# Two weight tiles of a token-mixing and MoE kernel, placed 64 bytes off multiples of 128 bytes

## What was changed

The first weight tile begins at byte 1216 of each partition in place of 1152 (a multiple of 128). `wo` follows `w7` directly and moves by 64 bytes as well. `xp` is rounded up to a multiple of 128, so it and all that lies behind it move by 128 bytes. The q and k tiles and the other early tiles that share the space of `w7` and `wo` move by 64 bytes with them.

```diff
         LINE = 512
         ROW = LINE * 4
-        W7 = 1152
+        W7 = 1152 + 64
         UNIT7 = 2 * 7 * P * 4
         WO = after(W7, 12 * UNIT7)
-        XP = after(WO, 16 * 2 * C * 4)
+        XP = after(WO, 16 * 2 * C * 4, 128)
         RAW = after(XP, 11 * 2 * LINE * 4)
```

## The program it belongs to

```python
qn = q / (np.linalg.norm(q, axis=1, keepdims=True) + 1e-06)
kn = k / (np.linalg.norm(k, axis=1, keepdims=True) + 1e-06)
s = kn.transpose(0, 2, 1) @ qn / tau
a = softmax(s)                      # over the last axis, with 1e-9 in the sum
x = v @ a                           # (2 x 6016) x 256
h = x @ w_in                        # 256 x 2048
x = (h - np.tanh(h)) @ w_out        # 2048 x 256
out = (sigmoid(x @ w_gate) * (x @ w_val)) @ w2_out   # 256 x 1536, 1536 x 256
```

## Where the time went without the edit

| what | value |
|---|---|
| median of 3 runs | 2175.64 us (2173.88 to 2175.86) |
| the profiled execution's own time | 2175.89 us |
| its span in the profile | 2173.8 us |
| granted TensorE clock, mean | 0.996 |
| TensorE matmul busy | 2157.6 us (99%) |
| TensorE weight load busy | 1811.4 us (83%) |
| VectorE, ScalarE, GpSimd busy | 1411.9, 1301.8, 319.9 us |
| DMA | 93.55 MB, mean 43 GB/s |

### One profiled run, no edit

The page is one execution under the profiler, slowest core; times in us unless marked ns, Lnnn a source line. Parts: engine busy times, 40 slices in busy tenths (PEclk is TensorE's granted clock), DMA queues, the critical chain, the costliest instruction groups (busy, mean ns, idle before and its releaser), DMA issues.

```text
span 2173.8 us, 27824 instructions
## 1 busy us (share of the span) xinstructions
PE 2157.6 (99%) x9653; PEld 1811.4 (83%) x9653; DVE 1411.9 (65%) x2143; ACT 1301.8 (60%) x2202; POOL 319.9 (15%) x473
## 2 busy tenths in 40 slices
PE   9999999999999999999999999999999999999999
PEld 8788888888888888888888888888888888888887
DVE  5676666667766665666656777777776666666654
ACT  4676666566665564555557666666676545555554
POOL 0442121211670000000044000000067000000000
PEclk9899999999999999999999999999999999999999
DMA  9101212112120010110111101101112101011000
GB/s 312 41 20 58 68 39 68 46 60 72 40 67 32 7 39 0 40 38 1 62 39 53 38 1 39 39 1 38 58 41 66 38 0 39 1 39 38 1 20 19
DMA packets 58844, 93.55 MB, mean 43 GB/s; under 512 B 4432, under 2 KB 36432, under 8 KB 58704
## 3 DMA queue, kind: packets, MB, share of 16 engines
q1 hardware_dynamic: 58704, 91.77, 12.6%
HBM read 67.11 MB, written 24.64 MB: 42 GB/s over the span
## 4 chain that ended last, share of the span: by engine, by line
PE 97%; DMA 1%; POOL 1%; ACT 1%; DVE 0%; issue 0%; SPq 0%; ACTq 0%; DVEq 0%
PE ring L347 51%; PE acc L347 41%; PE acc L541 2%; PE ring L541 2%; PE ring L607 1%; DMA raw<-x_kept 1%; PE acc L607 0%; PE acc L565 0%; DMA qk_raw<-k 0%; POOL w L499 0%; POOL wo L507 0%; ACT out_sb L981 0%; DVE work L1210 0%; ACT w L825 0%; POOL w_raw L488 0%
## 5 line engine op out<-in xcount | busy, mean ns | idle before, releaser
L347 PE MATMUL ring<-xp,w 128*128 128x512 f32 (+1 forms) x5040 | 1273.3, 387 | 2.8 <-DVE work L1210 2.7
L347 PEld LDWEIGHTS ring<-xp,w 128*128 128x128 f32 x5040 | 945.0, 188 | 185.1 <-DVE work L1210 4.6
L347 PE MATMUL acc<-gp,wo 128*128 128x512 f32 (+1 forms) x4032 | 1033.5, 386 | 1.5 <-ACT out_sb L981 0.7
L347 PEld LDWEIGHTS acc<-gp,wo 128*128 128x128 f32 x4032 | 755.9, 188 | 147.8 <-issue 1.5
L1210 DVE TENSOR_TENSOR work<-ring,work 128x512 f32<-128x512 f32 (+1 forms) x240 | 163.2, 680 | 251.7 <-PE ring L347 250.8
L959 ACT ACTIVATE gp<-work 128x512 fp32r<-128x512 f32 (+1 forms) x144 | 89.7, 623 | 322.4 <-DVE work L1236 322.4
L1202 DVE TENSOR_TENSOR ring<-ring,work 128x512 f32<-128x512 f32 (+1 forms) x240 | 165.1, 688 | 164.3 <-PE ring L347 162.8
L1256 DVE TENSOR_TENSOR gp<-work,gp 128x512 fp32r<-128x512 f32 (+1 forms) x240 | 169.5, 706 | 101.5 <-ACT gp L959 91.6
L1261 DVE TENSOR_TENSOR gp<-work,gp 128x512 fp32r<-128x512 f32 (+1 forms) x240 | 164.8, 687 | 102.7 <-ACT gp L967 102.7
L890 ACT ACTIVATE work<-ring 128x512 f32<-128x512 f32 (+1 forms) x240 | 141.1, 588 | 108.2 <-PE ring L347 108.2
L884 ACT ACTIVATE ring<-ring 128x512 f32<-128x512 f32 (+1 forms) x240 | 137.5, 573 | 17.8 <-PE ring L347 1.4
(11 more groups left out here) (102 smaller groups left out, 1594.4 us busy)
## 6 DMA issues: line engine op xcount, KB each, us to landing
raw<-v_t SPq DMA_DIRECT2D x16, 512.0 KB, 5.2
x_kept<-out_sb SPq DMA_DIRECT2D x16, 512.0 KB, 3.0
raw<-x_kept SPq DMA_DIRECT2D x16, 512.0 KB, 5.0
out_t<-out_sb SPq DMA_DIRECT2D x16, 512.0 KB, 2.9
wo_raw<-w_out SPq DMA_DIRECT2D x28, 256.0 KB, 3.0
qk_raw<-q SPq DMA_DIRECT2D x24, 256.0 KB, 2.6
qk_raw<-k SPq DMA_DIRECT2D x24, 256.0 KB, 3.0
qk_raw<-q SPq DMA_DIRECT2D x15, 384.0 KB, 3.7
```

What stands on the lines that cost most here:

```text
L347: ins = nc.tensor.matmul(out, w[c][a], x[c][d], start=first and n == 0, stop=last and n == len(terms) - 1, skip_group_check=True)
```

## On the chip

The kernel now needs 0.91% more time.

| | before | after |
|---|---|---|
| median | 2174.76 us (2173.33 to 2175.86, 4 runs) | 2194.89 us (2193.21 to 2196.48, 4 runs) |
| ratio | 1 | 1.0091, 95% interval 1.0079 to 1.0104 |
| the profiled execution's time, its span | 2175.89, 2173.8 us | 2193.21, 2191.1 us |
| granted TensorE clock | 0.996 | 0.996 |
| VectorE, ScalarE busy | 1411.9, 1301.8 us | 1418.2, 1306.4 us |

A forecast was written before the change was run, and what follows sets the result against it. TensorE's matmul stream, busy 99% of the span, was taken to set the time. With the longer fetch inside the slack, the terms summed to zero: 2176 us predicted, range 2166 to 2206 us.

The forecast's parts named there:

- the likeliest case: Weight loads: the longer fetch stays inside the 38.7 ns of slack, pace stays 226.7 ns; within 0.2%: chance 0.48.
- The step that failed: Between 188 ns weight loads under matmuls 226.7 ns apart: 38.7 ns of slack could hide a longer fetch, costing zero.
- The slower rivals: Weight loads: fifth line adds 3.3 ns each, 30 us; or whole load scales to 235 ns, 75 us; slower: 0.35.
- The faster rival: Weight changes: the 13.4 ns is a read collision the shift partly undoes; 1 ns each is 9 us; faster: 0.17.
- The early stretch: First 40 us, DMA-bound: q and k tiles share the shifted space; even 2% there is under 1 us.

## Looking back

### Why the prediction held its range and missed the likeliest case

The forecast was no change, 2176 us, in a range of 2166 to 2206 us, with a chance of 0.48 for a time within 0.2% and of 0.35 for a slower one; the time was 2194.9 us, 0.91% slower. That it lies in the range is in part luck: the upper end came from a rival whose mechanism the runs refute, and other shifts of the same kind took 2217.2 and 2224.1 us, outside it.

**The cause.** The position of the weight rows against the streamed rows costs the time; the alignment of either to 128 bytes by itself cost nothing where it was tried. The change moved the weights by 64 bytes and the streamed tiles by 128 and so put the weights 64 bytes below the streams, modulo 256; before they were level. From then on the 6048 matmuls of 512 columns started 229.0 in place of 226.8 ns apart, and the 3024 of 480 columns 218.3 in place of 216.7 ns (means over the trace); this adds up to 17.3 us. In the kernel, with all tiles 64 bytes off multiples of 128 together, the time was 2176.0 us against 2176.1 us (ratio 0.9999, 0.9991 to 1.0008). With all of them on multiples of 128, but the streams moved by 128, it was 2217.2 us (+41.1). Five versions and the change fit one table. The distances from one start to the next, at 512 columns, are taken in the kernel and in a sweep of TensorE alone (84 matmuls with their loads at each offset, nothing else running):

| weights minus streams, modulo 256 | kernel, time against before | kernel, ns | sweep, ns |
|---|---|---|---|
| 0 (before; all moved by 64) | 0, -0.1 us | 226.8 | 226.7 |
| 192 (the change; weights down 64; streams up 64) | +20.1, +17.9, +17.0 us | 229.0 | 228.9 |
| 160 (weights up 32, streams up 128) | +49.2 us | 233.4 | 233.5 |
| 128 (streams up 128) | +41.1 us | 233.1 | 232.4 |

The two tiles add up by it too. With w7 alone 64 bytes below its streams and wo level, 5040/9072 of 20.1 us are 11.2 us, and 12.1 us were measured. With wo alone 64 bytes off and the streams moved by 128, w7 stands at 128 and wo at 192: 5040/9072 of 41.1 us and 4032/9072 of 20.1 us are 31.8 us, and 32.0 us were measured. The times add up; the distances by tile do so less exactly (at 512 columns 230.4 ns after a matmul fed by wo, against 229.0 with both tiles at 192).

**What bounds the kernel.** The prediction said that TensorE's pace is all that matters, because its waits are a few microseconds. That was right: the distances between matmul starts account for all 17.3 us by which the spans of the two profiled executions differ (the medians differ by 20.1 us), 13.0 us in the matmuls of 512 columns and 4.3 us in those of 480.

**The step that failed.** A weight load lasts 188 ns and the matmuls start 226.7 ns apart, so the prediction saw 38.7 ns of slack between loads. The likeliest case was that a longer weight fetch would stay inside it and cost nothing. The loads were not longer at all (188 ns median in both kernels), and yet the distances grew from 226.7 to 229.0 ns. This slack did not protect the stream that flows beside the loads. The duration in the profile hid it: the record of a load does not show what it does to the matmul. The prediction also put the move of the streamed tiles at nothing, because they stay on multiples of 128. That was a second miss: it is half of what sets the position. Had they stayed where they were, the weights would lie 64 bytes above them, where the sweep has 233.3 ns; an estimate from that is 6.6 ns x 6048 = 40 us at 512 columns, and no kernel was run so.

**The slower rivals.** Of the 226.7 ns, 13.4 ns are over one cycle per column (213.3 ns for 512). One rival took the fifth 128-byte line that a shifted weight row touches to add a quarter to them, 3.3 ns each and 30 us. It was of the right size (2.2 ns each, 20 us measured) and wrong in its mechanism: a shift of 32 bytes also touches five lines and cost 49.2 us, and a version with four lines everywhere cost 41.1 us. Another, that the whole load would last 235 ns and cost 75 us, did not come: the loads kept their 188 ns.

**The faster rival.** It guessed that the 13.4 ns are a collision of loads and streams that start on the same part of a 128-byte line, and that the shift would undo some of it. That relative position counts is what the runs show, but modulo 256 bytes and not 128: weights 128 bytes off the streams took 232.4 ns in the sweep. The sign was wrong: at 512 columns level is the best position of the steps of 32 bytes that were tried, and the 13.4 ns remained there.

**The early stretch.** The prediction allowed under 1 us for the shifted q and k tiles. All of TensorE's time outside the products of the two layers changed by 0.1 us.

The Trainium skill, page "SBUF — State Buffer", section "Who interferes with whom", gives TensorE two independent read ports, one for the moving operand and one for the weights. By that one would expect the position of one against the other not to matter; the 0 to 49 us measured here by position alone say that the two are not independent in their timing, and the measurement decides. That the ports are where they meet is not shown. The Trainium skill, page "TensorE: Matmul & The Clock Gate", section "Back-to-back issue gap", gives N / 2.4 + 2.5 ns as the gap of a matmul by itself, by which an estimate for 512 columns is 215.8 ns. For a stream of pairs of load and matmul the same section of the Trainium skill gives about 131 ns at 512 columns. The traces here agree with neither: in no stretch of 512 columns, with a load of 4-byte weights before every matmul, was the distance shorter than 226.5 ns.

Open is the mechanism: why the position costs time, and why with a period of 256 bytes. A sweep could not tell which stream a load meets (that of its own matmul or of the one before). A shift of 16 bytes took 226.8 ns in one sweep and 233.3 in another, so something other than the offset counts there.

### What to carry to other kernels

When a kernel runs at TensorE's pace with a weight load before each matmul, look at the distance between matmul starts, not at the duration of loads; a few nanoseconds each are 1 or 2% of the time, and neither the waits nor the durations of the loads showed them here. Before tiles are moved, note where weights and streams lie against each other modulo 256 bytes. For 512 columns keep them level: an allocation ahead of one of them cost up to 2.3% here with every tile on a multiple of 32, and 1.9% with every tile on a multiple of 128. For other widths measure first, since level is not always best: in a sweep of TensorE alone 448 columns took 202.7 ns level and 200.0 ns with the weights at 192, and 256 columns 119.9 ns level and 117.7 ns at 64. No kernel was run with these. Take a sweep of one engine as a guide for the kernel only in the case that was checked in both: at 512 columns the two agreed within 0.7 ns, while 496 columns took 220.0 ns in the sweep and 222.2 ns in the kernel.

### What the runs showed of the hardware that was not expected

- The distance between 512-column matmuls depends on weight address minus stream address with a period of 256 bytes, from 226.7 ns (0) to 234.0 ns (96) in steps of 32 bytes, with TensorE alone and its granted clock at 1.00; the two directions differ (64 above: 233.3 ns, 64 below: 228.9 ns). At 480 columns the period is less exact: 217.7 ns at 128 and 219.8 at 384.
- The best offset depends on the width: 0 for 512 columns, 192 of the four tried for 448 (200.0 ns against 202.7 at 0), 64 of the two tried for 256 (117.7 ns against 119.9).
- Many of the mean distances of a stretch are multiples of 3.33 ns, 8 cycles at 2.4 GHz: 200.0, 210.0, 216.7, 220.0, 226.7 and 233.3 ns.
- Widths cost unequally: with TensorE alone 13.3 ns over one cycle per column at 512 and 496, 16.7 ns at 504 and 464. Matmuls of 504 columns lay 226.7 ns apart, as far as those of 512. In the kernel 496 columns took 222.2 ns, 15.5 ns over their columns.
- A version with five pairs of 512 columns and one of 448 in place of four and two of 480 beat the kernel before by a little: 2171.1 us against 2175.3 us, ratio 0.9982 (0.9973 to 0.9990).
